# Pooled attention: a fourth score bank, one chunk of keys a tile early, and the output scaled on Pool

### What does this kernel compute?

```python
q_pool = q.reshape(B, H, S // 2, 2, D).mean(axis=3)      # B 4, H 8, S 1152, D 64
scores = (1 / sqrt(D)) * q_pool @ k.T
attn = exp(scores - max(scores))
attn = attn / (sum(attn) + 1e-9)
x = attn @ v                                             # as [B, 576, 512]
u = x + (x.T @ U @ V).T
out = u + relu(u @ w_ch1) @ w_ch2
```

### Which lines change?

The six banks of scores and turned probabilities and the two single ones become two groups of four: the scores get four banks, the turned probabilities three, the output of the values one. The chunk of the last 384 keys alternates between two banks by tile; its scores and its maximum for the next tile are issued ahead of the two other chunks, and its exponential (the tail) comes behind the copies of ACT. The turned output goes into the second bank of the turned probabilities, in two parts, and ACT copies it into SBUF (x_stage); Pool adds the row sums and scales the output from there. The third window's first half moves into its own pair, the halves of the windows start one tile earlier, and the loops over the pairs are written out. At the end of the last pair VectorE adds the two parts and scales them straight from PSUM. The diff, with removed lines mostly left out:

```diff
         u_ab = under_hidden.enter_context(nc.sbuf_tensor("u_ab", [P, NQT, 2, RR], F32))
-        trio = [whole.enter_context(nc.psum_tensor(f"trio{n}", [P, 3, BANK], F32)) for n in range(2)]
-        solo = [whole.enter_context(nc.psum_tensor(f"solo{n}", [P, BANK], F32)) for n in range(2)]
+        quad = [whole.enter_context(nc.psum_tensor(f"quad{n}", [P, 4, BANK], F32)) for n in range(2)]
+        trio = [quad[n][:, 0:3, :] for n in range(2)]
+        solo = [quad[n][:, 3, :] for n in range(2)]
...
-            row_sum = sb("row_sum", [P, 2, NQT])
+            row_sum = sb("row_sum", [P, 2, 2, NQT])
+            x_stage = sb("x_stage", [P, XB, P])
             inv_sum = sb("inv_sum", [P, NQT])
-            ps_scores, ps_probs = trio
-            ps_out, ps_x = solo
+            ps_scores, ps_probs, ps_out = quad[0], quad[1][:, 0:3, :], quad[1][:, 3, :]
...
+            def bank(g, c):
+
+                return 2 + g % 2 if c == 0 else c - 1
+
+            def keys(c):
+
+                return slice(2 * C3, S) if c == 0 else slice((c - 1) * C3, c * C3)
+
+            TURN_ORDER = [(1, 2, 3), (4, 0)]
+
+            def window_at(t):
+
+                return {4: (0, 0, 0), 5: (0, 0, 1), 6: (0, 1, 0), 7: (0, 1, 1),
+                        8: (0, 2, 0), 0: (1, 2, 1), 1: (1, 3, 0), 2: (1, 3, 1)}.get(t)
...
+                def add_sums(j):
+
+                    pool.wait_ge(probs_ready, tiles(j + 1, 0))
+                    sums = row_sum[:, j % 2, :, :]
+                    nc.gpsimd.tensor_scalar(sums[:, 0, :], sums[:, 0, :], 1e-9, 1.0, ALU.add, ALU.mult
+                                            ).then_inc(sum_guarded, 1)
+                    pool.wait_ge(sum_guarded, j + 1)
+                    nc.gpsimd.tensor_tensor(sums[:, 0, :], sums[:, 0, :], sums[:, 1, :], ALU.add
+                                            ).then_inc(sum_safe, 1)
+
+                def normalise(j):
+
+                    def scaled(rows, tile, count, at, x):
+                        n0, n1 = rows
+                        return nc.gpsimd.tensor_tensor(
+                            X[n0:n1, tile:tile + count, j, :], x_stage[n0:n1, at:at + count, x * D:(x + 1) * D],
+                            inv_sum[n0:n1, tile:tile + count, None].broadcast_to([n1 - n0, count, D]), ALU.mult)
+
+                    pool.wait_ge(inv_ready, j + 1)
+                    pool.wait_ge(x_staged, 2 * j + 2)
+                    scaled((0, P), 1, MIX, 0, 0).then_inc(x_part, 1)
+                    scaled((0, P), MIX + 1, MIX, 0, 1)
+                    scaled((0, P), 0, 1, MIX, 0).then_inc(x_part, 1)
+                    pool.wait_ge(x_part, 3 * j + 2)
+                    scaled((HALF, P), MIX, 1, MIX, 1).then_inc(x_part, 1)
+                    pool.wait_ge(x_part, 3 * j + 3)
+                    pool.sem_inc(x_ready, 1)
...
+                        add_sums(i - 1)
...
+                    if not first:
+                        normalise(i - 1)
...
+                def scores(g, c):
+
+                    i, t = divmod(g, NQT)
+                    if c == 0:
+                        if t == 0:
+                            pe.wait_ge(k_cut[0], i + 1)
+                            pe.wait_ge(q_cut[0], i + 1)
+                        if t == MIX:
+                            pe.wait_ge(k_cut[1], i + 1)
+                            pe.wait_ge(q_cut[1], i + 1)
+                        if g > 1:
+                            pe.wait_ge(probs_ready, g - 1)
+                    elif g > 0:
+                        pe.wait_ge(probs_head, g)
...
+                            mm = pe.matmul(ps_scores[:, bank(g, c), 0:C3], qT[part][:, col:col + P],
+                                           kT[x][:, keys(c)], start=(n == 0), stop=(n == 2 * len(parts) - 1))
...
+                def turn_out(i, n, into):
+
+                    for m, b in enumerate(TURN_ORDER[n]):
+                        mm = pe.transpose(ps_probs[:, into, m * P:(m + 1) * P], o_hi[:, b * P:(b + 1) * P], ident[:, :])
                     mm.then_inc(x_turned, 1)
...
+                for c in range(3):
+                    scores(0, c)
+
+                for g in range(LAST + 1):
+                    i, t = divmod(g, NQT)
+                    turning = t - TURN_AT if i > 0 and t in (TURN_AT, TURN_AT + 1) else None
+                    if g < LAST:
+                        scores(g + 1, 0)
+                    if g > 0:
+                        turn_probs(g - 1, 2)
+                    if window_at(t) is not None:
+                        late, w, half = window_at(t)
+                        if i >= late:
+                            values(i - late, w, half)
+                    if turning is not None:
+                        pe.wait_ge(o_added, i)
+                        pe.wait_ge(pT_lo, 3 * g - 1)
+                        turn_out(i - 1, turning, 1)
+                    if g < LAST:
+                        scores(g + 1, 1)
+                        scores(g + 1, 2)
+                    turn_probs(g, 0)
+                    if turning is not None:
+                        pe.wait_ge(x_staged, 2 * i - 1 + turning)
+                    turn_probs(g, 1)
+                turn_probs(LAST, 2)
...
+                def exp_head(g):
+                    i, t = divmod(g, NQT)
+                    act.wait_ge(max_ready, g + 1)
+                    if g >= 3:
+                        act.wait_ge(probs_turned, 3 * g - 6)
+                    nc.scalar.activation(probs[g % 3][:, 0:2 * C3].rearrange("p (c n) -> p c n", n=C3),
+                                         ps_scores[:, 0:2, 0:C3],
+                                         ACT.Exp, bias=neg_max[:, t:t + 1], accum_out=row_sum[:, i % 2, 0, t:t + 1]
+                                         ).then_inc(probs_head, 1)
+
+                def exp_tail(g):
+                    i, t = divmod(g, NQT)
+                    nc.scalar.activation(probs[g % 3][:, 2 * C3:S], ps_scores[:, bank(g, 0), 0:C3],
+                                         ACT.Exp, bias=neg_max[:, t:t + 1], accum_out=row_sum[:, i % 2, 1, t:t + 1]
+                                         ).then_inc(probs_ready, 1)
...
+                def stage_out(i, n):
+                    at, count = 3 * n, len(TURN_ORDER[n])
+                    if i > 0:
+                        act.wait_ge(x_ready, i)
+                    act.wait_ge(x_turned, 2 * i + n + 1)
+                    nc.scalar.activation(x_stage[:, at:at + count, :],
+                                         ps_probs[:, 1, 0:count * P].rearrange("p (n m) -> p n m", m=P),
+                                         ACT.Copy).then_inc(x_staged, 1)
...
+                for g in range(LAST + 1):
+                    i, t = divmod(g, NQT)
+                    exp_head(g)
+                    if g > 0:
+                        cut_probs(g - 1, 2)
+                    if i > 0 and t in (TURN_AT, TURN_AT + 1):
+                        stage_out(i - 1, t - TURN_AT)
+                    if window_at(t) is not None:
+                        late, w, half = window_at(t)
+                        if half == 1 and i >= late:
+                            copy_out(i - late, w)
+                    exp_tail(g)
+                    cut_probs(g, 0)
+                    cut_probs(g, 1)
+                cut_probs(LAST, 2)
...
+                def part_of_max(g, c):
+                    dve.wait_ge(scores_full, 3 * g + c + 1)
+                    nc.vector.tensor_reduce(part_max[:, g % NQT, c:c + 1], ps_scores[:, bank(g, c), 0:C3], AX_X,
+                                            ALU.max).then_inc(max_part, 1)
...
+                def invert(i):
+                    dve.wait_ge(sum_safe, i + 1)
+                    if i > 0:
+                        dve.wait_ge(x_ready, i)
+                    nc.vector.reciprocal(inv_sum[:, :], row_sum[:, i % 2, 0, :]).then_inc(inv_ready, 1)
...
+                for g in range(LAST + 1):
+                    i, t = divmod(g, NQT)
+                    if g > 0:
+                        cut_probs(g - 1, 0)
+                    if g < LAST:
+                        part_of_max(g + 1, 0)
+                    if g > 0:
+                        cut_probs(g - 1, 1)
+                        cut_probs(g - 1, 2)
+                    if g < LAST:
+                        part_of_max(g + 1, 1)
+                        part_of_max(g + 1, 2)
+                        row_max(g + 1)
+                    if i > 0 and t == TURN_AT:
+                        invert(i - 1)
+                for c in range(3):
+                    cut_probs(LAST, c)
+                invert(PAIRS - 1)
+                dve.wait_ge(out_copied, 4 * PAIRS)
+                nc.vector.tensor_tensor(o_hi[:, :], o_hi[:, :], o_lo[:, :], ALU.add).then_inc(o_added, 1)
...
```

(130 more changed lines are left out.)

60 lines of the change are left out of this document (7 added, 53 removed).

### What does the profiler show before the change?

How to read it: one execution, slowest core, us unless ns; L and a number is a source line. 1 busy time by engine, 2 the same in 40 slices (tenths; PEclk the granted TensorE clock), 3 DMA queues, 4 the chain that set the end, 5 groups by cost and what they waited for, 6 DMA issues and landing times. The chain is left out here.

```text
span 999.9 us, 17197 instructions
## 1 busy us (share of the span) xinstructions
PE 953.2 (95%) x5648; PEld 856.1 (86%) x5648; DVE 579.3 (58%) x1353; ACT 521.4 (52%) x1276; POOL 383.7 (38%) x294
## 2 busy tenths in 40 slices
PE   4899999999999999999999999999999999999998
PEld 3788888888888888888888679999899999999997
DVE  5888988898889888988898362122121221221211
ACT  3788878888878888888888344111111111111110
POOL 5645865585568556855773075100000000000000
PEclk9999999999999999999999999999999999999999
DMA  8324422442244225422420180000000100100000
GB/s 201 79 56 104 118 59 71 106 108 69 59 118 106 66 64 118 101 64 71 118 58 2 51 286 1 1 32 1 1 32 1 31 0 0 32 0 0 32 1 32
DMA packets 26526, 61.28 MB, mean 61 GB/s; under 512 B 5632, under 2 KB 9728, under 8 KB 26496
## 3 DMA queue, kind: packets, MB, share of 16 engines
q1 hardware_dynamic: 26496, 60.90, 23.4%
HBM read 56.16 MB, written 4.72 MB: 61 GB/s over the span
## 5 line engine op out<-in xcount | busy, mean ns | idle before, releaser
L474 DVE TENSOR_REDUCE part_max<-trio 128x1 f32<-128x384 f32 x432 | 217.1, 550 | 66.6 <-PE trio L322 61.9
L424 ACT ACTIVATE pT_hi<-trio 128x384 fp32r<-128x384 f32 x432 | 192.8, 493 | 86.4 <-PE trio L335 84.9
L418 ACT ACTIVATE probs<-trio,neg_max 128x768 f32<-128x768 f32 (+1 forms) x288 | 211.5, 746 | 14.7 <-DVE neg_max L479 14.7
L485 DVE TENSOR_TENSOR pT_lo<-trio,pT_hi 128x384 fp32r<-128x384 f32 x432 | 212.8, 547 | 2.1 <-ACT pT_hi L424 2.1
L829 DVE SCALAR_TENSOR_TENSOR hT<-trio,hT 128x384 fp32r<-128x384 f32 x96 | 53.5, 558 | 274.4 <-ACT hT L773 274.4
L335 PE MATMUL trio<-ident,probs 128*128 128x128 f32 x1296 | 191.2, 275 | 20.6 <-DVE pT_lo L485 20.6
L773 ACT ACTIVATE hT<-trio 128x384 fp32r<-128x384 f32 x96 | 47.3, 492 | 306.1 <-PE trio L675 306.1
L335 PEld LDWEIGHTS trio<-ident,probs 128*128 128x128 f32 x1296 | 153.9, 141 | 36.2 <-DVE pT_lo L485 24.4
L686 PE MATMUL trio<-w_hi,hT 128*128 128x512 f32 x576 | 179.1, 392 | 0.0
L675 PE MATMUL trio<-uT_hi,w_hi 128*128 128x384 f32 x384 | 131.1, 341 | 0.0
L675 PE MATMUL trio<-uT_lo,w_hi 128*128 128x384 f32 x384 | 129.4, 337 | 0.0
(11 more groups left out here) (75 smaller groups left out, 1469.9 us busy)
## 6 DMA issues: line engine op xcount, KB each, us to landing
q_raw<-in_q_dram SPq DMA_DIRECT2D x64, 288.0 KB, 5.1
k_rawA<-in_k_dram SPq DMA_DIRECT2D x32, 288.0 KB, 4.3
k_rawB<-in_k_dram SPq DMA_DIRECT2D x32, 288.0 KB, 4.3
w_raw<-in_moe_w_ch_dram SPq DMA_DIRECT2D x16, 512.0 KB, 9.7
v_rawA<-in_v_dram SPq DMA_DIRECT2D x16, 288.0 KB, 2.7
v_rawB<-in_v_dram SPq DMA_DIRECT2D x16, 288.0 KB, 2.8
out_dram<-X SPq DMA_DIRECT2D x16, 256.0 KB, 2.1
out_dram<-X SPq DMA_DIRECT2D x4, 128.0 KB, 2.4
```

The source lines that it names most:

```text
L418: nc.scalar.activation(probs[t % 3][:, lo * C3:hi * C3].rearrange("p (c n) -> p c n", n=C3), ps_scores[:, lo:hi, 0:C3], ACT.Exp, bias=neg_ ...
L424: nc.scalar.activation(pT[0][:, 3 * c:3 * c + 3, t * P:(t + 1) * P], ps_probs[:, c, 0:C3].rearrange("p (n m) -> p n m", n=3), ACT.Copy).th ...
L474: nc.vector.tensor_reduce(part_max[:, t, c:c + 1], ps_scores[:, c, 0:C3], AX_X, ALU.max).then_inc(max_part, 1)
L485: nc.vector.tensor_tensor(pT[1][at], ps_probs[:, c, 0:C3].rearrange("p (n m) -> p n m", n=3), pT[0][at].bitcast(F32), ALU.subtract).then_i ...
```

### How long did it take before?

| what | us |
|---|---|
| time, median of 3 runs (lowest to highest) | 1002.92 (1002.66 to 1002.99) |
| the profiled execution's own time | 1001.73 |
| its span in the profile | 999.9 |
| PE busy in the span | 953.2 (95%) |
| PEld busy | 856.1 (86%) |
| DVE busy | 579.3 (58%) |
| ACT busy | 521.4 (52%) |
| POOL busy | 383.7 (38%) |

### Faster or slower?

Faster: a run takes 1.7% less time than it did.

The kernel after takes 985.12 us (985.01 to 985.75, four runs) against 1002.79 us of the kernel before beside it: a ratio of 0.9825, 95% interval 0.9808 to 0.9842, so 17.7 us less.

What follows compares the result with a forecast made beforehand. It took a loop through three engines as the bound, then ACT's order or TensorE, whichever is longer per tile: 0.8 us over 16 pairs, 13 us, plus perhaps 3 at the end; 1003 less 16 is 987 us, range 968 to 1001.

Steps and rivals of the forecast that it cites:

- 0.8 us a pair in the tiles: Attention tiles: 32.5 us a pair against 33.3 now, over 16 pairs 13 us.
- the end of the attention: Half a window already multiplied there and the addition off Pool: perhaps 3 us more.
- the sum: Pair of tiles: three copying at 3.65, one copying and staging at 4.0, five at about 3.5, making 32.5 us.
- the shortened loop: Attention loop through three engines, from head to head of the exponential: 3.55 us a tile, brought to some 2.9.
- takes one of the three score chunks and its maximum off the loop: Attention loop: about 0.35 us of matmul and 0.50 of maximum leave it.
- the next limits: Behind the loop, per tile: ACT's order, 2.85 us or 3.65 with a window copy; TensorE about 3.4 us.
- ACT's own order: Head, tail and three copies on ACT: 2.85 us, about 0.8 more with a window copy, 3.65 on four tiles in nine.
- The cost of the staging: ACT's order in the attention: staging adds some 0.4 us on two tiles.
- The other side: Late tail and output turning stall TensorE on most tiles: 3.8 us a tile, kernel 1015 us; slower 0.14.

### Why was the prediction right in its number and wrong in its cause?

The kernel takes 985.12 us after 1002.79; 987 us (968 to 1001) was forecast, from 0.8 us a pair in the tiles and 3 us at the end of the attention.

**The main cause, which the sum did not price.** The kernel before added the row sums on VectorE, between the maxima in the seventh and ninth step of a pair, by an instruction with two inputs in SBUF. Where it started while Pool was in an instruction (29 of 48 times), it ended with Pool's: it took 0.73 us beside a subtraction on Pool and 1.21 us at worst, against 0.15 with Pool between instructions. The chain to the next exponential stood behind it. With that addition written as a reduction with one input, in the same place and nothing else changed but that the constant 1e-9 was left out, the kernel before took 991.41 us; with the sums moved to Pool alone, 991.37 (beside 1003.3 for the kernel before). That is 12 of the 17.7 us. The prediction named the sums, as one thing among others that VectorE does, and gave them no term: it took the shortened loop for the source. The change with the sums left on VectorE was not tried, so how much of the wait the early chunk would have hidden by itself is not shown.

**The step that failed: "takes one of the three score chunks and its maximum off the loop", worth about 0.85 us.** The loop did get shorter, and where TensorE has no window to multiply it shows: the second and third tile of the first pair took 3.50 us before, 3.14 after, and 3.58 with the chunk put back beside the two others and the fourth bank kept. But in all other pairs six of nine tiles already ran at 3.50 to 3.56 us, and the next limits lay just there, as the prediction itself said: TensorE, for which ACT waits, in tiles 2, 7 and 9 (3.38 to 3.44 us after), ACT's own order where a window is copied (3.60). The early issue is worth 3 us in all, or less: with the chunk put back the kernel took 988.06 us, and a pair 0.06 us more. Against the kernel before with one-input sums (32.88 us a pair) all else in the change comes to nothing in the middle of the attention (32.97). It gains 0.7 us in the fourth tile and 0.5 in the second, seventh and ninth, and pays 1.0 in the two tiles that stage the output and 0.3 in three that copy a window. What the rest of the change does give lies in the first pair (1.7 of its 2.7 us; 1.0 is once more the wait, in the ninth tile) and at the end of the attention (3.2 us).

**Why the number came out all the same.** That the forecast of 0.8 us a pair met the measured 0.78 is luck. The prediction took 33.3 us a pair before and 32.5 after; measured were 33.75 and 32.97. It had divided 300 us by 81 heads, which bound only 80 steps, and it put the sixth tile at 4.0 us where it took 4.35, the fourth at 3.5 where it took 3.85 and the fifth at 3.5 where it took 3.74; the other tiles took 0.04 to 0.12 us less than it said. Both sums were short by about the same 0.45 us, so their difference was right. It meant the 0.8 us for the shortened loop; the seventh and ninth tile alone gave 1.25 us, and 0.9 of that came with the one-input sums too. A limit counted tile by tile can give the right end point without giving the cause of the start point.

**The fourth tile** fell from 4.54 to 3.85 us. Before, TensorE made 12 score matmuls there beside nine of a window; after, no window falls into it. It is 3.84 also with the third chunk put back beside the others, so the early issue did not do it. Whether the moved window or the fourth bank did was not tried apart: taking the banks back also put the tail of the exponential into the loop, and that kernel took 1068.15 us.

**The cost of the staging**, ACT's copy of the turned output, was sized at 0.4 us on two tiles; the fifth and sixth together rose by 1.0 us. The copies themselves are of that size (0.38 us in the sixth). What the sum left out is ACT's wait for the turned output before them, 0.64 us in the fifth and 0.54 in the sixth, where TensorE turns it behind nine matmuls of a window. With the turning one tile earlier the sixth fell by 0.75 us, the fourth rose by 0.84, and the kernel took 985.43 us: there TensorE waits 0.88 us for the shared bank, and the doubled scores queue behind it. The handing over cost about the same in both places, each of which meets other work; whether it would in a place that meets none is open.

**The end of the attention** gave 3.2 us of the span (449.7 us from the last head to the end before, 446.5 after), about the 3 us that were forecast. Kernels with the same end differ there by 1 to 2 us (449.3 to 451.1 with the old one, 446.5 to 447.9 with the new). The last copy of a window, the addition and the first load of the weights, before and after:

```profile
563.14 0.41 ACT L435 ACTIVATE o_lo<-solo 64x288 f32<-64x288 f32 x1
...
563.69 1.53 POOL L261 TENSOR_TENSOR o_hi<-o_hi,o_lo 128x640 f32<-128x640 f32 x1 [17.57 <-ACT o_lo L435]
...
569.52 2.62 SPq L851 DMA_DIRECT2D w_raw<-in_moe_w_ch_dram  x5
```

```profile
547.34 0.41 ACT L481 ACTIVATE o_lo<-quad 64x288 f32<-64x288 f32 x1
...
547.77 0.82 DVE L598 TENSOR_TENSOR o_hi<-o_hi,o_lo 128x640 f32<-128x640 f32 x1 [6.96 <-ACT o_lo L481]
...
553.26 7.27 SPq L870 DMA_DIRECT2D w_raw<-in_moe_w_ch_dram  x9
```

From the last head to the last copy it is 12.9 us before (550.28 to 563.14) and 10.5 after (536.84 to 547.34), where half a window was already multiplied; from there to the load 6.4 and 5.9, where the addition takes 0.82 us on VectorE and took 1.53 on Pool. No run isolates these.

**The other side**, 1015 us if the late tail and the turning stalled TensorE on most tiles, did not come. TensorE does wait for the tail, 61 times for 23.0 us in all, but in the middle pairs only in the four tiles that copy a window, 0.25 to 0.68 us each; only the fourth and the sixth take 3.8 us or more.

### What carries over to other kernels?

Write out the critical loop's step tile by tile before pricing a change: a mean of 3.75 us hid six tiles at 3.5 and three at 4.0 to 4.5, and nearly all that a pair gave came from the three. Look at the spread of a small instruction's duration, not at its mean or its idle time: one that takes 0.14 to 1.21 us for three numbers is waiting for another engine, and a form with one SBUF input (here a reduction) can end that wait without moving any work. When a resource is shared to make room, look for the wait that comes with it at the place that shares it: 0.88 us on TensorE, where the shared bank was wanted a tile earlier.

### What did the runs show of the hardware?

A two-input addition on VectorE with both inputs in SBUF ended with the Pool instruction that was under way (284.45 against 284.44 us; 29 of 29 within 3 to 27 ns), and the record books the whole wait as its busy time: VectorE shows no idle time there, and the waits show no line for it. A reduction of the same six numbers with one input, from 134 to 156 ns in all 48 cases, did not wait, though Pool was in an instruction beside 43 of them. The Trainium skill gives the mechanism in "SBUF — State Buffer", section "SBUF: two separate sides": the port pair that VectorE and Pool share is an exclusive lock, which a VectorE instruction with two SBUF inputs needs against a Pool instruction that reads SBUF. The trace agrees, with 0.73 us beside Pool and 0.15 us without.
